# Loading three blocks of a weight straight from its matrix, and only its sums by way of scratch

**Profile.** The page is one execution under the profiler, slowest core; times in us unless marked ns, Lnnn a source line. Parts: engine busy times, 40 slices in busy tenths (PEclk is TensorE's granted clock), DMA queues, the critical chain, the costliest instruction groups (busy, mean ns, idle before and its releaser), DMA issues.

```text
span 771.2 us, 13217 instructions
## 1 busy us (share of the span) xinstructions
PE 728.5 (94%) x4688; PEld 671.2 (87%) x4688; DVE 454.9 (59%) x1036; ACT 339.0 (44%) x764; POOL 180.3 (23%) x187
## 2 busy tenths in 40 slices
PE   7999999988999978997679999999999999999998
PEld 5777777778999978997669999999999999998998
DVE  7778777888473247323495895795647417435431
ACT  5977777754352232222134444434343242342422
POOL 1868516410019999200000000000010000100100
PEclk9999999999999988998899999999999999999999
DMA  7689563155448997698975625754680010100101
GB/s 233 224 284 344 185 231 101 61 180 178 151 157 282 315 342 237 238 382 328 414 256 179 212 66 182 233 182 151 239 326 1 25 38 0 46 15 0 61 0 62
DMA packets 82514, 137.68 MB, mean 179 GB/s; under 512 B 5536, under 2 KB 57248, under 8 KB 81568
## 3 DMA queue, kind: packets, MB, share of 16 engines
q1 hardware_dynamic: 82464, 137.03, 51.2%
HBM read 80.06 MB, written 56.95 MB: 178 GB/s over the span
## 4 chain that ended last, share of the span: by engine, by line
PE 68%; DVE 12%; DMA 7%; POOL 5%; issue 4%; ACT 3%; SPq 1%; DVEq 0%; ACTq 0%; POOLq 0%
PE bank L1837 4%; PE bank L1839 4%; PE bank L1838 4%; PE bank L1679 3%; PE wide L1694 3%; PE bank L1876 3%; DMA r_scr<-late 3%; PE bank L1877 3%; PE bank L1878 3%; PE bank L1985 2%; PE bank L1987 2%; PE bank L1986 2%; PE bank L1804 2%; PE bank L1802 2%; PE bank L1803 2%
## 5 line engine op out<-in xcount | busy, mean ns | idle before, releaser
L1837 PE MATMUL bank<-xs,w1s 128*128 128x384 f32 x336 | 115.9, 345 | 9.9 <-DVE tok L1393 8.7
L1839 PE MATMUL bank<-xs,w1s 128*128 128x384 f32 x336 | 114.6, 341 | 0.0
L1838 PE MATMUL bank<-xs,w1s 128*128 128x384 f32 x336 | 114.6, 341 | 0.0
L868 POOL TENSOR_TENSOR vl<-vr,vh 128x512 fp32r<-128x512 f32 x8 | 11.3, 1407 | 401.5 <-ACT vh L1146 401.5
L1022 ACT ACTIVATE rk<-tok 128x768 fp32r<-128x768 f32 x72 | 60.6, 847 | 91.5 <-PE wide L1878 30.4
L1876 PE MATMUL bank<-rk,w2q 128*128 128x384 f32 x208 | 72.1, 347 | 18.4 <-DVE rk L1400 11.2
L1005 ACT ACTIVATE sums_u<-bank 128x384 f32<-128x384 f32 x72 | 35.4, 491 | 101.1 <-PE bank L1839 95.9
L881 ACT ACTIVATE sc<-sc,mn 128x256 f32<-128x256 f32 (+1 forms) x144 | 67.0, 468 | 21.3 <-DVE mn L1206 21.2
L1837 PEld LDWEIGHTS bank<-xs,w1s 128*128 128x128 f32 x336 | 65.0, 193 | 12.5 <-DVE tok L1393 9.9
L1877 PE MATMUL bank<-rk,w2q 128*128 128x384 f32 x208 | 70.5, 339 | 0.0
L1878 PE MATMUL bank<-rk,w2q 128*128 128x384 f32 x208 | 70.5, 339 | 0.0
(11 more groups left out here) (217 smaller groups left out, 1847.5 us busy)
## 6 DMA issues: line engine op xcount, KB each, us to landing
r_scr<-tok SPq DMA_DIRECT2D x19, 768.0 KB, 4.4
w2q<-w_scr SPq DMA_DIRECT2D x7, 2048.0 KB, 13.6
tok<-r_scr SPq DMA_DIRECT2D x18, 768.0 KB, 5.3
qkraw<-qk SPq DMA_DIRECT2D x32, 288.0 KB, 4.3
w1raw<-w SPq DMA_DIRECT2D x32, 256.0 KB, 4.6
wc_scr<-wprep SPq DMA_DIRECT2D x12, 512.0 KB, 4.1
w_scr<-tok SPq DMA_DIRECT2D x12, 512.0 KB, 3.6
u_scr<-tok SPq DMA_DIRECT2D x6, 768.0 KB, 4.9
```

The source lines that it names most:

```text
L1837: pe.matmul(o, wh, ah, start=(k == 0 and m in FRESH), stop=False, skip_group_check=True)
L1838: pe.matmul(o, wl, ah, start=False, stop=False, skip_group_check=True)
L1839: last = pe.matmul(o, wh, al, start=False, stop=(k == 1), skip_group_check=True)
```

**Timings so far.**

- median of 3 executions: 771.54 us (770.56 to 773.52)
- the profiled execution: 773.02 us, its span 771.2 us
- TensorE (PE) busy: 728.5 us, 94% of the span
- VectorE busy: 454.9 us, 59%
- ScalarE busy: 339.0 us, 44%
- GpSimd busy: 180.3 us, 23%
- DMA: 137.68 MB, mean 179 GB/s
- chain that ended last: PE 68%, DVE 12%, DMA 7%, POOL 5%

**Computes.**

```python
# x: (4, 576, 512), from attention with 8 heads of 64, window 128
h = xt @ U @ V                      # mixing over the 576 tokens, rank 32
u = x + h.transpose(0, 2, 1)
ch = np.maximum(u @ w_ch1, 0.0) @ w_ch2   # 512 -> 2048 -> 512: "up", "down"
x = u + ch
h = np.maximum(x @ w_in, 0.0)       # halves u and v, 512 each
v_n = (v - mu) / np.sqrt(var + 1e-06)
gated = u * (w_spatial @ v_n + b_spatial)
return gated @ w_out
```

**Change tried.** The scratch for w_ch2 now holds only the four sums S1 to S4. GpSimd makes the sums and splits of one unit in two steps of two sums each, with three staging places in turn. The plain blocks A11, A12 and A22 (passes 1, 2 and 4) are loaded from w_ch2 itself into the place where they are used, and GpSimd splits them there; "down" waits for these splits. The four result blocks of "up" are read back from unit 19 on in another order, and fewer bytes of weights are loaded before "down". At the join DVE makes its sums in another order (FIRST_T), adds u for blocks 11 and 12 of the first group later (at the pass 7), and the first two remainders earlier. Smaller parts: preparing the weights of the last block starts one step later, GpSimd makes the sums of the second unit of w_ch1, and the last mixing product alternates between two pairs of banks.

```diff
--- before.py
+++ after.py
@@ -93,17 +93,17 @@
-W2_UNIT = {9: 0, 10: 1, 11: 2, 12: 3, 13: 4, 15: 5, 16: 6, 18: 7}
-LATE = 19
-WC_AFTER = {0: [0, 1], 1: [2, 3], 2: [4], 3: [5, 6], 4: [7, 8, 9], 5: [10, 11, 12], 6: [13], 7: [14, 15, 16]}
-WC_LOAD = {3: [2, 3], 4: [4], 5: [5, 6], 6: [7, 8, 9], 7: [10, 11, 12], 8: [13], 9: [14, 15, 16]}
-WC_STORE = {3: [0, 1], 5: [2, 3], 6: [4], 7: [5, 6], 8: [7, 8, 9], 9: [10, 11, 12], 10: [13], 12: [14, 15, 16]}
-FIRST_T = {(2, 2): [(3, 0)], (2, 3): [(3, 1), (2, 0)], (6, 0): [(2, 1), (4, 0)], (6, 1): [(3, 2), (2, 2)],
-           (6, 2): [(3, 3), (2, 3)], (6, 3): [(1, 0), (4, 1)], (5, 0): [(1, 1), (4, 2)],
-           (5, 1): [(1, 2), (4, 3)], (5, 2): [(1, 3)]}
+W2_LOAD = {7: [0, 1], 9: [2], 10: [3], 11: [4], 12: [5], 15: [6], 16: [7]}
+W2_STORE = {9: 0, 10: 1, 11: 2, 12: 3, 13: 4, 14: 5, 17: 6, 18: 7}
+LATE = 18
+WC_AFTER = {1: [0, 1], 2: [2], 3: [3, 4], 4: [5, 6, 7], 5: [8, 9, 10], 6: [11], 7: [12, 13, 14], 8: [15, 16]}
+WC_LOAD = {p + 2: ms for p, ms in WC_AFTER.items()}
+WC_STORE = {p + 4: ms for p, ms in WC_AFTER.items()}
+FIRST_T = {(2, 1): [(3, 0), (2, 0)], (2, 2): [(3, 1), (2, 1)], (2, 3): [(3, 2), (2, 2)], (6, 0): [(3, 3), (2, 3)],
+           (6, 1): [(4, 0), (1, 0)], (6, 2): [(4, 1), (1, 1)], (6, 3): [(4, 2), (1, 2)], (5, 0): [(4, 3), (1, 3)]}
 NEXT_T = {(4, 1): [(3, 0)], (4, 2): [(3, 1)], (4, 3): [(3, 2), (2, 0)], (2, 0): [(3, 3), (2, 1)], (2, 1): [(2, 2)],
@@ -167,14 +167,20 @@
         pd = ExitStack()
-        w2q = {m: sb(pd, f"w2q{m}", [P, 2, UNITS, QP], F32R) for m in (4, 3)}
+        w2q = {m: sb(pd, f"w2q{m}", [P, UNITS, 2, QP], F32R) for m in (4, 3)}
         sums_d = sb(pd, "sums_d", [P, 3, 2, HT], F32)
...
         for m in (1, 2, 6, 5, 7):
-            w2q[m] = sb(pd, f"w2q{m}", [P, 2, UNITS, QP], F32R)
+            w2q[m] = sb(pd, f"w2q{m}", [P, UNITS, 2, QP], F32R)
         pd.close()
+        pr = ExitStack()
+        w2raw = {4: sb(pr, "w2raw4", [P, UNITS, 2, QP], F32)}
+        pr.enter_context(nc.sbuf_tensor("gap7", [P, 15616], F32))
+        for m in (1, 2):
+            w2raw[m] = sb(pr, f"w2raw{m}", [P, UNITS, 2, QP], F32)
+        pr.close()
         flat = tok[:].rearrange("p k t -> p (k t)")
@@ -234,8 +240,7 @@
         r_out = [sem(f"r_out{i}") for i in range(2)]
-        w2_out_t = sem("w2_out_t")
-        w2_out_s = [sem(f"w2_out_s{i}") for i in range(2)]
+        w2_out = [sem(f"w2_out{i}") for i in range(3)]
         weights_in = [sem(f"weights_in{i}") for i in range(SLOTS)]
@@ -281,7 +286,7 @@
         w2_low = sem("w2_low")
-        w2_slow = sem("w2_slow")
+        ready_in = sem("ready_in")
         xs_t3 = sem("xs_t3")
@@ -371,12 +376,11 @@
-        def w2_sums(kk):
-            return wst[:, :, :] if kk % 2 else tok[:, 0:4, 2 * HT + QP:2 * HT + 2 * QP]
-        w2_top = [tok[:, 0, 2 * HT + 2 * QP:2 * HT + 3 * QP], tok[:, 1:3, 2 * HT + 2 * QP:2 * HT + 3 * QP],
-                  tok[:, 0:4, 2 * HT:2 * HT + QP]]
+        def w2_two(n):
+            if n % 3 == 2:
+                return wst[:].rearrange("p (q h) c -> p q (h c)", h=2)
+            return tok[:, 2 * (n % 3):2 * (n % 3) + 2, 2 * HT:2 * HT + 2 * QP]
         def wc_total(slot):
@@ -456,8 +460,6 @@
-            load_wc(0)
-            load_wc(1)
             load_qk(0, 2)
@@ -485,23 +487,24 @@
                 else:
-                    sp.wait_ge(w2_out_t, 4 * 16 * (kk - 1))
+                    sp.wait_ge(w2_sum, 4 * (kk - 1))
                 for i, j in ((0, kk), (1, kk + UNITS)):
...
             def store_w2(kk):
-                ra, rb = w2_of(kk)
-                sp.wait_ge(w2_low, 2 * (kk + 1))
-                for h, a11, rest in ((0, w2_top[0], w2_top[1]),
-                                     (1, ra[:, 0:QP], rb.rearrange("p (q c) -> p q c", c=QP))):
-                    sp.dma_start(w2_scr[A11, :, h, kk, :], a11).then_inc(w2_out_t, 16)
-                    sp.dma_start(w2_scr[A12:A22 + 1, :, h, kk, :].rearrange("q p c -> p q c"),
-                                 rest).then_inc(w2_out_t, 16)
-                sp.wait_ge(w2_slow, 2 * (kk + 1))
-                for h, four in ((0, w2_top[2]), (1, w2_sums(kk))):
-                    sp.dma_start(w2_scr[S1:S4 + 1, :, h, kk, :].rearrange("q p c -> p q c"),
-                                 four).then_inc(w2_out_s[kk % 2], 16)
+                for n in (2 * kk, 2 * kk + 1):
+                    q = S1 + 2 * (n % 2)
+                    sp.wait_ge(w2_low, n + 1)
+                    sp.dma_start(w2_scr[q:q + 2, :, kk].rearrange("q p h c -> p q (h c)"),
+                                 w2_two(n)).then_inc(w2_out[n % 3], 16)
+            def load_direct(m):
+                r, c = {1: (0, 0), 2: (UNITS, 0), 4: (UNITS, QP)}[m]
+                sp.dma_start(w2raw[m][:, :, 1, :],
+                             w2[r * P:(r + UNITS) * P, c:c + QP].rearrange("(k p) c -> p k c", p=P)
+                             ).then_inc(weights_in[m], 16)
             def load_w2q(m):
@@ -586,31 +589,31 @@
                     store_u(2, 1)
-                if s == UNITS - 1:
-                    load_w2(0)
-                    load_w2(1)
-                if s in W2_UNIT:
-                    kk = W2_UNIT[s]
-                    store_w2(kk)
-                    if kk + 2 < UNITS:
-                        load_w2(kk + 2)
+                if s in W2_STORE:
+                    store_w2(W2_STORE[s])
+                for kk in W2_LOAD.get(s, []):
+                    load_w2(kk)
                 if s == LATE + 1:
-                    sp.wait_ge(w2_out_t, 4 * 16 * UNITS)
-                    for i in range(2):
-                        sp.wait_ge(w2_out_s[i], 2 * 16 * UNITS // 2)
+                    for i in range(3):
+                        sp.wait_ge(w2_out[i], 16 * len(range(i, 2 * UNITS, 3)))
                     sp.wait_ge(xs_lo, 7 * G)
                     for i in range(2):
-                        sp.wait_ge(r_out[i], 16 * len([n for n in range(LATE) if n % 2 == i]))
-                    for n in "ab":
-                        load_raw(0, n, 0)
-                        load_raw(0, n, 1)
-                for m, ago in ((1, 21), (2, 22), (6, 23)):
-                    if s == ago:
-                        sp.wait_ge(up_p, UP_AT[(s - 2, 3)])
-                        load_w2q(m)
-                if s == LATE + 2:
+                        sp.wait_ge(r_out[i], 16 * LATE // 2)
+                    load_raw(0, "a", 0)
+                    load_raw(0, "a", 1)
+                if s == 20:
+                    load_raw(0, "b", 0)
+                    load_raw(0, "b", 1)
+                if s >= 20:
+                    sp.wait_ge(up_p, UP_AT[(s - 1, 3)])
+                if s == 20:
+                    load_direct(1)
+                elif s == 21:
+                    load_direct(2)
                     load_raw(0, "d", 0)
                     load_raw(0, "d", 1)
+                elif s == 22:
+                    load_w2q(6)
             sp.wait_ge(up_p, UP_AT[(NU - 1, 3)])
@@ -624,9 +627,9 @@
             load_w2q(3)
+            load_direct(4)
             load_u(0, 22)
             store_x2(0, 11)
-            load_w2q(4)
             next_raw(1, "a", 0)
@@ -760,46 +763,62 @@
+            def w1_sum_1():
+                ra, rb = w1_of(1)
+                a11, a12, a21, a22 = ra[:, 0:QP], ra[:, QP:2 * QP], rb[:, 0:QP], rb[:, QP:2 * QP]
+                for i in range(2, 4):
+                    pool.wait_ge(w1_in[i], 16)
+                pool.wait_ge(w1_slow, 1)
+                pool.tensor_tensor(wst[:, 0], a21, a22, ALU.add).then_inc(w1_sum, 1)
+                pool.tensor_tensor(wst[:, 2], a11, a21, ALU.subtract).then_inc(w1_sum, 1)
+                pool.wait_ge(w1_sum, 5)
+                pool.tensor_tensor(wst[:, 1], wst[:, 0], a11, ALU.subtract).then_inc(w1_sum, 1)
+                pool.wait_ge(w1_sum, 7)
+                pool.tensor_tensor(wst[:, 3], a12, wst[:, 1], ALU.subtract).then_inc(w1_sum, 1)
+            def split_two(n):
+                two = w2_two(n)
+                x, hi = two[:, :, QP:2 * QP], two[:, :, 0:QP].bitcast(F32R)
+                pool.tensor_copy(hi, x).then_inc(w2_hi, 1)
+                pool.wait_ge(w2_hi, n + 1)
+                pool.tensor_tensor(x.bitcast(F32R), x, hi, ALU.subtract).then_inc(w2_low, 1)
             def split_w2(kk):
                 ra, rb = w2_of(kk)
-                pair = rb.rearrange("p (q c) -> p q c", c=QP)
-                s = w2_sums(kk)
+                a11, a21, a12, a22 = ra[:, 0:QP], ra[:, QP:2 * QP], rb[:, 0:QP], rb[:, QP:2 * QP]
+                one, two = w2_two(2 * kk)[:, :, QP:2 * QP], w2_two(2 * kk + 1)[:, :, QP:2 * QP]
                 for i in range(2):
                     pool.wait_ge(w1_in[2 * (kk % 2) + i], 16 * (UNITS // 2 + kk // 2 + 1))
-                if kk >= 2:
-                    pool.wait_ge(w2_out_s[kk % 2], 2 * 16 * (kk // 2))
-                elif kk == 0:
+                if kk == 0:
                     pool.wait_ge(xs_lo, 14)
-                else:
```

(116 more changed lines are left out.)

**Predicted.** The prediction took the kernel as bound by TensorE, which starves in the stretch changed. It summed 11 us (middle of "up") + 10 us (join) - 1 us (GpSimd beside VectorE) = 20 us, predicting 751 us, range 742 to 762.

**Outcome.** New time over old: 0.9643, so faster.

The changed kernel takes 744.45 us (median of 4, 744.08 to 744.79) against 772.0 us (770.56 to 773.52): ratio 0.9643, 95% interval 0.9623 to 0.9663.

A forecast was written before the change was run, and what follows sets the result against it.

The forecast's parts named there:

- the first term: Middle of "up": 11 of the 13 us lost there come back, mainly from 6.3 MB less written to scratch.
- the second: The join, where "down" starts: 10 of the 22 us lost there come back.
- TensorE starves from 240 to 400 us, by 13 and 22 us: Four windows, 240 to 400 us: 78 matmuls too few in the first two (13 us), 130 in the last two (22 us).
- The first loss is DMA; 6.3 MB less writing gives 11 us back: Middle of "up": weight writes delay result stores, VectorE waits 18.7 us; dropping about 19 us of DMA time returns 11 us.
- Where 'down' starts, 10 of 22 us come back: The join: fewer, earlier loads and later additions of u return 10 us; then VectorE's chain of sums sets the pace.
- A result store takes 12.60 us behind loads and holds the last passes of 'up': End of "up": one result store, slow behind weight and result loads, delays the last passes; part of the 22 us loss.
- Minus 1 us for GpSimd beside VectorE: The join: 1 us taken off the gain because GpSimd works beside VectorE.
- The way to slower: The join: GpSimd's late plain-block splits slow VectorE, "down" waits for first weights, nothing won there; about 778 us, slower 0.04.

**Why the prediction was right, and where it was not.**

The kernel has two big products, "up" (with w_ch1, in 24 units of 7.28 us of matmuls) and "down" (with w_ch2). The change takes 27.55 us off (772.0 to 744.45 us). The prediction added 11 us in the middle of "up" and 10 us where "down" starts, took off 1 us, and named 751 us with a range that holds the result. Between fixed points of the program the traces show 29.0 us between the two profiled executions. The main cause is a set of in-order queues that no longer wait ahead of work that TensorE needs: 12.1 us in the first passes of "down", 8.2 in the middle of "up", 7.4 at its end. These figures hold the idle time and the matmuls at half clock that followed it, at the end of "up" 4.8 and 2.5 us.

That the total falls in the range owes something to luck: the first term was too high, the second half of what it should have been, and 4.3 us came from a part that was given no term.

- **"TensorE starves from 240 to 400 us, by 13 and 22 us": right as a loss.** Nothing behind this stretch changed (362.63 and 362.72 us from there to the end). Not all of it was starving: in the middle of "up" 3.2 of 12.3 us were matmuls at half clock.
- **"The first loss is DMA; 6.3 MB less writing gives 11 us back": the gain was 8.2 us, and the cause was wrong.** This is the step that failed. The DMA engines were 0.97 busy, and I took that for the limit. In the kernel before with only the result stores of "up" issued by ScalarE, they were 1.01 busy at 340 GB/s, TensorE did 232 matmuls in 40 us in place of 209, and the middle of "up" became 5.9 us shorter with bytes and splits unchanged. SyncE issues everything else in program order. Its round per unit kept to the pace of GpSimd's splits of w_ch2 (9.4 to 10.5 us per unit, against 7.28 us of matmuls), and the result stores that free VectorE's buffers stood behind. Doing the dropped splits again in the changed kernel cost 13.5 us in that stretch with the DMA engines 0.58 busy, though that overstates them (the stretch became longer than before the change); putting the dropped stores back alone cost 5.0 us, part of it because SyncE has more to issue and then waits for their landing too. With ScalarE issuing the result stores, the splits cost 4.2 us and the bytes nothing that shows. So GpSimd's shorter work counts for most; the exact division is open. I had written "GpSimd also gets less to do there" and given it no number.
- **"Where 'down' starts, 10 of 22 us come back": mis-sized, it was 19.5.** The 7.7 us wait of VectorE for u (the input that is added to the result of "down") was read rightly: with the additions of u put back early alone the stage took 8.1 us more. I took VectorE's own chain of sums for the new limit and so cut the term in half; but the new order of its sums is worth 4.1 us of that stage by itself, and loading 1 MB in place of 2 MB for three weights 4.5 us. These overlap and do not add up to 12.1.
- **"A result store takes 12.60 us behind loads and holds the last passes of 'up'": half right.** The store was late and did hold VectorE, for 5.5 us. But with all loads back at their sizes and times of before, the end of "up" took 10.92 us all the same, without a stop of TensorE. What differs is the order in VectorE's queue: before, the first two remainders (the low parts of the split inputs) that "down" needs stood behind that wait; the change put them ahead. This is worth 7.4 us by the traces. It is argued from this comparison, and was not undone alone.
- **"Minus 1 us for GpSimd beside VectorE": wrong place.** The cost was in the attention, 3.0 us in these two executions and 1 to 4 us over all that were profiled, part of it clock. GpSimd's moved sums stand there ahead of a remainder that TensorE waits 2.0 us for. With them one step later this wait is gone and the kernel takes 741.91 us.
- **Not forecast: 4.3 us in units 4 to 8 of "up".** The mixing product with two pairs of banks makes 2.75 of them. The other 1.5 us are nine matmuls that ran at half clock behind a wait of 2.4 us in the kernel before; with the wait put back alone, they ran at full clock.
- **The way to slower** (GpSimd late with the plain blocks, 778 us) did not occur, but exists: with the splits done again and the result stores issued by ScalarE, "down" waited 14.4 us for its first weight and the kernel took 765.43 us. The 778 us were not worked out; with nothing won where "down" starts and the 11 us kept, the sum is about 760 us.

**What to carry to other kernels.**

When transfers are issued by one engine in program order, look at the distance between issues of the transfer that matters before blaming bandwidth, and compare it with the pace of the work, here 9.4 to 10.5 us against 7.28. Put work that the bottleneck needs ahead of any wait in an in-order queue, be it a transfer behind another engine's result or two small splits behind a buffer. And a full DMA engine is no proof: make one run with the bytes kept and the order changed, and one the other way round. Count a stop of TensorE with the matmuls at half clock that can follow it.

**What the runs showed of the hardware.**

With DMA engines that were 1.01 busy at 340 GB/s, TensorE did 232 matmuls in 40 us, where 236 fit. A stop of TensorE was followed by a stretch at the lower clock in some executions and not in others: after the same wait of 2.4 us, nine matmuls started 0.32 us apart in one kernel (granted clock 0.91 over those 20 us) and none in another (1.00). An elementwise operation of VectorE with two inputs in SBUF that starts beside one of GpSimd took 2.60 us in place of 0.95, ending just after GpSimd's 2.43 us: idle GpSimd time beside a VectorE chain is not free. Moving the issue of 24 stores to ScalarE cost nothing that can be measured in the changed kernel (745.4 us against 744.45).
